# Inducing-point attention and two MoE layers: x loaded transposed, squares turned by VectorE, stacks built by DMA

**Profile.** How to read it: one execution, slowest core, us unless ns; L and a number is a source line. 1 busy time by engine, 2 the same in 40 slices (tenths; PEclk the granted TensorE clock), 3 DMA queues, 4 the chain that set the end, 5 groups by cost and what they waited for, 6 DMA issues and landing times.

```text
span 996.4 us, 12799 instructions
## 1 busy us (share of the span) xinstructions
PE 973.0 (98%) x4757; PEld 819.2 (82%) x4757; DVE 652.1 (65%) x1177; ACT 865.2 (87%) x1778; POOL 25.6 (3%) x38
## 2 busy tenths in 40 slices
PE   7689999999999999999999999999999999999998
PEld 4446888888888888888888888888888888888887
DVE  3277766667667666766766676676666667667654
ACT  3359999989999999999999999999999999999986
POOL 0080000000000000000000000000000000000000
PEclk9889999999999999999999999999999999999999
DMA  9700000000000000000000000000000000000000
GB/s 208 260 1 1 1 11 11 0 11 11 1 11 11 11 1 11 11 1 11 10 2 9 11 11 1 11 11 1 11 11 10 1 10 11 1 11 11 9 3 21
DMA packets 9689, 18.80 MB, mean 19 GB/s; under 512 B 835, under 2 KB 8515, under 8 KB 8635
## 3 DMA queue, kind: packets, MB, share of 16 engines
q1 hardware_dynamic: 9627, 17.98, 6.1%
HBM read 11.58 MB, written 6.39 MB: 18 GB/s over the span
## 4 chain that ended last, share of the span: by engine, by line
PE 93%; DMA 3%; ACT 2%; DVE 1%; SPq 1%; issue 0%; DVEq 0%
PE ps L539 9%; PE ps L519 9%; PE ps L518 9%; PE ps L541 9%; PE ps L517 9%; PE ps L540 9%; PE ps L474 9%; PE ps L476 9%; PE ps L475 9%; PE ps L490 9%; DMA x_blk<-x_blocks 3%; PE ps L452 1%; ACT leaky L611 1%; ACT relu_hi L612 1%; SPq L268 0%; PE ps L347 0%
## 5 line engine op out<-in xcount | busy, mean ns | idle before, releaser
L761 DVE TENSOR_TENSOR gelu_lo<-gelu,gelu_hi 128x480 fp32r<-128x480 f32 x416 | 273.7, 658 | 190.9 <-ACT gelu_hi L630 190.2
L740 DVE TENSOR_TENSOR relu_lo<-leaky,relu_hi 128x480 fp32r<-128x480 f32 x416 | 275.7, 663 | 104.6 <-ACT relu_hi L612 102.6
L629 ACT ACTIVATE gelu<-ps 128x480 f32<-128x480 f32 x416 | 240.0, 577 | 81.6 <-PE ps L541 80.1
L612 ACT ACTIVATE relu_hi<-ps 128x480 fp32r<-128x480 f32 x416 | 248.2, 597 | 0.0
L611 ACT ACTIVATE leaky<-ps 128x480 f32<-128x480 f32 x416 | 243.7, 586 | 1.3 <-PE ps L490 1.3
L630 ACT ACTIVATE gelu_hi<-ps 128x480 fp32r<-128x480 f32 x416 | 237.5, 571 | 0.0
L474 PE MATMUL ps<-relu_lo,w_out_hi 128*128 128x480 f32 x416 | 161.9, 389 | 0.5 <-DVE relu_lo L740 0.5
L539 PE MATMUL ps<-y_lo,w_in_hi 128*128 128x480 f32 x416 | 158.4, 381 | 0.4 <-ACT gelu_hi L630 0.4
L476 PE MATMUL ps<-relu_hi,w_out_hi 128*128 128x480 f32 x416 | 158.4, 381 | 0.0
L490 PE MATMUL ps<-a_stack,g_stack 128*128 128x480 f32 x416 | 158.0, 380 | 0.0
L475 PE MATMUL ps<-relu_hi,w_out_lo 128*128 128x480 f32 x416 | 158.0, 380 | 0.0
(11 more groups left out here) (85 smaller groups left out, 636.6 us busy)
## 6 DMA issues: line engine op xcount, KB each, us to landing
out_chunks<-out_sb SPq DMA_DIRECT2D x26, 240.0 KB, 2.0
x_blk<-x_blocks SPq DMA_DIRECT2D x4, 960.0 KB, 15.9
w_out_sb<-w_out SPq DMA_DIRECT2D x2, 1024.0 KB, 28.1
w_in_sb<-w_in SPq DMA_DIRECT2D x2, 1024.0 KB, 32.5
x_blk<-x_blocks SPq DMA_DIRECT2D x8, 240.0 KB, 5.4
x_t<-x_transposed SPq DMA_DIRECT2D x1, 960.0 KB, 22.4
x_blk<-x_blocks SPq DMA_DIRECT2D x1, 480.0 KB, 27.5
inducing_sb<-inducing_transposed SPq DMA_DIRECT2D x1, 16.0 KB, 1.8
```

The lines of the kernel that those rows point to most:

```text
L612: nc.scalar.activation(relu_hi[:, p % DEPTH, :], h1, ACT.Prelu, alpha=SLOPE).then_inc(relu_ready, 1)
L740: nc.vector.tensor_tensor(relu_lo[:, p % DEPTH, :], leaky[:, p % DEPTH, :], relu_hi[:, p % DEPTH, :].bitcast(fp32), ALU.subtract).then_inc ...
L761: nc.vector.tensor_tensor(gelu_lo[:, f % DEPTH, :], gelu[:, f % DEPTH, :], gelu_hi[:, f % DEPTH, :].bitcast(fp32), ALU.subtract).then_inc( ...
```

**Timings so far.**

- time, median of 3 runs: 1000.3 us (999.17 to 1000.55)
- profiled execution: 998.19 us, span 996.4 us
- TensorE matmul busy: 973.0 us (98%)
- ScalarE busy: 865.2 us (87%)
- VectorE busy: 652.1 us (65%)
- GpSimd busy: 25.6 us (3%)
- chain that ended last: PE 93%, DMA 3%, ACT 2%, DVE 1%, SPq 1%

**Task.**

```python
# x: 12480 tokens x 128, inducing: 32 x 128, w_in: 128 x 2048, w_out: 2048 x 128; all float32
def mab(q, kv):
    s = scale * (q @ kv.T)
    s = s - s.max(-1, keepdims=True)
    a = np.exp(s)
    a /= a.sum(-1, keepdims=True) + 1e-09
    return a @ kv
h = mab(inducing, x)                       # stage 1: 32 x 128
z = mab(x, h)                              # stage 2: 12480 x 128
u = z @ w_in1;  y = np.maximum(0.01 * u, u) @ w_out1
v = y @ w_in2;  out = (v * (1 / (1 + np.exp(-1.702 * v)))) @ w_out2
```

**Modification.** x is loaded only with channels on the partitions and turned to tokens in stage 1. The mass of stage 1 scales the fold matrix, and one matmul per part folds and turns h. The scores of chunk 0 are computed straight with tokens on the partitions; all others are turned by VectorE in squares of 32x32, exponentiated in the first 20 steps, normalised group by group, turned back, and laid into a_stack by 16 DMAs per chunk. relu_hi is made by VectorE from step 21 on, y_hi by ScalarE straight from PSUM. The banks, the loads and the places of the output copy are laid out anew. The core of the diff:

```diff
-        H1_BANK, H2_BANK, Y_BANK, OUT_BANK = (0, 1), (2, 3), (4, 7), (5, 6)
+        S2_BANK, H2_BANK, Y_BANK, OUT_BANK = 6, (2, 3), (4, 7), 5
...
+    SCORES_AT = ((0, 0), (0, 6), (0, 8), (0, 10), (0, 12), (0, 14), (1, 0))
+    EXP_AT = ((0, 3), (0, 9), (0, 11), (0, 13), (0, 15), (1, 1), (1, 3))
+    NORM_AT = ((0, 4),) + tuple((4 * g - 1, 2) for g in range(1, GROUPS))
+    HI_BY_ACT = TILES + LAG_IN2
...
 SyncE:
+            for i in range(CHUNKS + 2):
+                t = i - 2
+                if exists(t):
+                    sp.wait_ge(out_copied, t + 1)
+                    sp.dma_start(out_chunks[t, :, :], out_sb[:, t % 2, :]).then_inc(out_stored[t % 2], 16)
+                c = i + 1
+                if exists(c):
+                    g = c // 4
+                    first = c * BLOCK - GROUPS2[g][0]
+                    sp.wait_ge(stack_turned, 2 * (g + 1))
+                    if c >= 2:
+                        sp.wait_ge(h1_ready, (c - 1) * TILES)
+                    for s in range(4):
+                        for q in range(QUARTERS):
+                            source = (hi_t, lo_t)[s // 2]
+                            sp.dma_start(a_stack[s * M:(s + 1) * M, c % 2, q * BLOCK:(q + 1) * BLOCK].bitcast(fp32),
+                                         source[q * M:(q + 1) * M, first:first + BLOCK]).then_inc(stack_loaded[c % 2], 16)
...
 TensorE:
-                nc.tensor.matmul(ps[:, FOLD_BANK, 0:C + 1], fold[:, :], h_part[:, g, :],
-                                 start=(g == 0), stop=(g == len(GROUPS1) - 1))
-            nc.tensor.transpose(ps[:, HT_BANK, 0:128], h_rows[:, :], ident[:, :]).then_inc(ht_turned, 1)
+            for k in range(2):
+                nc.tensor.matmul(ps[:, HT_BANK, 0:128], h_part[:, k, :], fold_r[:, :], start=(k == 0), stop=False)
+            pe.wait_ge(h_added, GROUPS - 2)
+            nc.tensor.matmul(ps[:, HT_BANK, 0:128], h_part[:, 2, :], fold_r[:, :], start=False, stop=True).then_inc(ht_folded, 1)
...
+                last = nc.tensor.matmul(ps[0:BLOCK, FIRST_BANK, q * M:(q + 1) * M], x_t_q[:, q, 0:BLOCK], h_t[:, 0:M],
+                                        start=True, stop=True)
...
                         if p == 0:
-                            pe.wait_ge(stack_ready, i + 1)
+                            pe.wait_ge(stack_loaded[i % 2], 256 * stacks_before(i))
...
+                        out = ps[:, OUT_BANK, 0:TOK]
+                        if t >= 1 and f == 0:
+                            pe.wait_ge(out_copied, t)
...
-                    if p == STEP_STACK and exists(i + 1):
-                        turn_pack(i + 1, 1 - half)
...
 ScalarE:
+                        if n < HI_BY_ACT:
+                            nc.scalar.activation(leaky[:, p % DEPTH, :], h1, ACT.Prelu, alpha=SLOPE)
+                            nc.scalar.activation(relu_hi[:, p % DEPTH, :], h1, ACT.Prelu, alpha=SLOPE).then_inc(relu_ready, 1)
+                        else:
+                            nc.scalar.activation(leaky[:, p % DEPTH, :], h1, ACT.Prelu, alpha=SLOPE).then_inc(relu_ready, 1)
...
 VectorE, one step p of iteration i:
                         dve.wait_ge(relu_ready, n + 1)
+                        if n >= HI_BY_ACT:
+                            nc.vector.tensor_copy(relu_hi[:, p % DEPTH, :], leaky[:, p % DEPTH, :]).then_inc(relu_hi_ready, 1)
+                            dve.wait_ge(relu_hi_ready, n - HI_BY_ACT + 1)
                         nc.vector.tensor_tensor(relu_lo[:, p % DEPTH, :], leaky[:, p % DEPTH, :],
                                                 relu_hi[:, p % DEPTH, :].bitcast(fp32), ALU.subtract).then_inc(relu_split, 1)
-                    if p == STEP_OUT and exists(i - 2):
-                        dve.wait_ge(out_ready, i - 1)
-                        nc.vector.tensor_copy(out_sb[:, half, :], ps[:, OUT_BANK[half], 0:TOK]).then_inc(out_copied, 1)
...
                     if exists(t):
                         dve.wait_ge(gelu_ready, t * TILES + f + 1)
                         nc.vector.tensor_tensor(gelu_lo[:, f % DEPTH, :], gelu[:, f % DEPTH, :],
                                                 gelu_hi[:, f % DEPTH, :].bitcast(fp32), ALU.subtract).then_inc(gelu_split, 1)
+                    if p == STEP_OUT and exists(i - 2):
+                        t = i - 2
+                        dve.wait_ge(out_ready, t + 1)
+                        nc.vector.tensor_copy(out_sb[:, t % 2, :], ps[:, OUT_BANK, 0:TOK]).then_inc(out_copied, 1)
+                    for g in range(GROUPS):
+                        prepare_scores(g, since(SCORES_AT[g], i, p))
+                        normalise(g, since(NORM_AT[g], i, p))
```

More of the change, by code:

```diff
@@ L97, in attention_moe_kernel @@
[L97 to L104 removed]
+        peaks = sb("peaks", [128, GROUPS], fp32)
+        peak_bias = sb("peak_bias", [128, GROUPS], fp32)
@@ new lines, in attention_moe_kernel @@
+        probs = sb("probs", [BLOCK, 2, 4 * 128], fp32, early)
+        scores_t = sb("scores_t", [128, 2, WIDE], fp32, early)
+        early.close()
+        leaky = sb("leaky", [128, DEPTH, TOK], fp32)
+        relu_hi = sb("relu_hi", [128, DEPTH, TOK], fp32r)
+        relu_lo = sb("relu_lo", [128, DEPTH, TOK], fp32r)
+        sb("rest_of_stage1", [128, (2 * QUARTERS * 4 * C + 2 * 4 * 128 + 2 * WIDE) - 3 * DEPTH * TOK], fp32)
+        early = ExitStack()
+        w_out1_sb = sb("w_out1_sb", [128, HIDDEN], fp32, early)
@@ L218, in exists, with since, stacks_before, h1_bank @@
         def exists(chunk):
[L219 to L257, removed]
+            return 0 <= chunk < CHUNKS
+        def since(begin, i, p):
+            return (i - begin[0]) * TILES + p - begin[1]
+        def stacks_before(c):
+            return (c + 1) // 2
+        def h1_bank(n):
+            return n % 4 if n < TILES + 4 else n % 2
+        def h1_before(n):
+            return max((k for k in range(max(0, n - 8), n) if h1_bank(k) == h1_bank(n)), default=None)
         block = ctx.enter_context(nc.Block())
@@ L262, in _, with load_x @@
         def _(sp):
+            def load_x(g):
+                sp.dma_start(x_t_q[:, :, tokens(g)], x_t_dram[:, :, tokens(g)]).then_inc(x_loaded[g], 16)
             sp.dma_start(inducing_sb[:, :], inducing_transposed).then_inc(ind_loaded, 16)
[L264 to L274, removed]
+            for q in range(QUARTERS):
+                sp.dma_start(x_t_q[:, q, tokens(0)], x_t_dram[:, q, tokens(0)]).then_inc(x_quarter_loaded[q], 16)
@@ L351, in s1, with turn_x @@
-            def s1(g):
-                if g in X_T_LOADED:
-                    pe.wait_ge(x_t_loaded[g], 16)
-                if g >= 1:
-                    pe.wait_ge(exp1_ready, g)
-                for q in range(QUARTERS):
-                    if g not in X_T_LOADED:
-                        pe.wait_ge((x_t_even, x_t_odd)[q % 2], 2 * turned_before(g) + q // 2 + 1)
-                    last = nc.tensor.matmul(ps[q * M:(q + 1) * M, S1_BANK, 0:n_tokens(GROUPS1[g])], inducing_sb[:, :],
-                                            x_t_q[:, q, tokens(GROUPS1[g])], start=True, stop=True)
+            def turn_x(g, q):
+                if g == 0:
+                    pe.wait_ge(x_quarter_loaded[q], 16)
+                elif q == 0:
+                    pe.wait_ge(x_loaded[g], 16)
+                k = g * QUARTERS + q
+                if k >= len(X_BANK):
+                    before = k - len(X_BANK)
+                    pe.wait_ge((x_even_copied, x_odd_copied)[before % 2], before // 2 + 1)
+                for j in range(n_blocks(g)):
+                    t = (GROUPS1[g][0] + j) * BLOCK
+                    last = nc.tensor.transpose(ps[0:BLOCK, X_BANK[k % len(X_BANK)], j * C:(j + 1) * C],
+                                               x_t_q[:, q, t:t + BLOCK], ident[:, :])
+                last.then_inc(x_turned, 1)
@@ L361, in s1 @@
+            def s1(g):
+                if g >= 1:
+                    pe.wait_ge(x_loaded[g], 16)
+                if g >= 2:
+                    pe.wait_ge(exp1_ready, g - 1)
+                for q in range(QUARTERS):
+                    last = nc.tensor.matmul(ps[q * M:(q + 1) * M, S1_BANK[g % 2], 0:n_tokens(g)], inducing_sb[:, :],
+                                            x_t_q[:, q, tokens(g)], start=True, stop=True)
                 last.then_inc(s1_ready, 1)
             def turn_p1(g):
-                first, end = GROUPS1[g]
@@ L365, in turn_p1 @@
                 pe.wait_ge(exp1_ready, g + 1)
-                for b in range(first, end):
-                    last = nc.tensor.transpose(ps[0:BLOCK, P1_BANK, (b - first) * 128:(b - first + 1) * 128],
-                                               scores_t[:, b * BLOCK:(b + 1) * BLOCK], ident[:, :])
+                if g >= 1:
+                    pe.wait_ge(p1_copied, g)
+                for j in range(n_blocks(g)):
+                    last = nc.tensor.transpose(ps[0:BLOCK, P1_BANK, j * 128:(j + 1) * 128],
```

(250 more changed lines are left out.)

501 lines of the change are left out of this document (183 added, 318 removed).

**Outcome.** The edit cost 4.0% of the run time.

The changed kernel takes 1037.78 us (median of 4 runs, 1037.54 to 1043.17), the kernel before 999.73 us: a ratio of 1.0395 (95% interval 1.0359 to 1.0431). It is slower by 38 us, inside the forecast range.

What follows compares the result with a forecast made beforehand. The prediction took TensorE to bound the kernel from about 100 us on. It summed 1000.3 - 10 - 7 + 2 + 45 + 5 = 1035 us and said 1032 us, between 1010 and 1046 in 8 of 10 cases.

Steps and rivals of the forecast that it cites:

- TensorE bounds the steady part: From about 100 us on, TensorE has no idle time; only what it is spared or made to wait for counts.
- The size of the border: At 25 chunk borders TensorE waits 1.8 us for VectorE's copy of the one output bank: +45 us.
- Another 5 us where VectorE also normalises: In six chunks where VectorE also normalises, it runs late by perhaps another 0.9 us: +5 us.
- Transposes taken off TensorE: Four transposes of each chunk's stack, 0.41 us, are spared TensorE for 25 chunks: -10 us.
- The head: Ahead of the steady part: folding h in its transpose about -3 us, h_t to first leaky about -4 us.
- +2 us in chunk 0: VectorE's extra squares in the first chunk may give back 2 us.
- The other side: Copy ready in time, borders free, only transposes and head count: about 984 us; faster by over 0.2% had chance 0.10.
- The 3 us that the forecast took off its sum: Part of the lateness may overlap, so the sum of 1035 us was stated as 1032 us.
- The rivals: Set before the second-bank run: VectorE's added work or the stacks' 400 DMAs keep it above 1025 us; no chance given.

**Why the prediction was right.**

The main cause of the loss is the wait at each chunk border for the one bank that the layer-2 outputs are summed in. VectorE copies that bank behind gelu_lo, which itself waits for the gelu of the same step, so TensorE stands idle at 25 borders. Giving the outputs a second bank, with nothing else altered but the waits that belong to it, brought the changed kernel from 1037.8 to 992.0 us, 0.9% under the kernel before (0.9909, 0.9894 to 0.9924). Putting the one bank and the late copy alone into the kernel before raised it from 1000.95 to 1048.98 us; 46.9 us of that lie between its first and last output copy, where the wait is.

Point by point:

- *TensorE bounds the steady part, so a border's wait is lost for good.* Held. A chunk takes 36.64 us with the wait and 34.88 us with two banks, so a steady border costs 1.76 us. The trace puts the idle time at the first out matmul: 38.6 us in 25 waits, 48.7 us counted at the weight loads. Neither figure is the cost. The idle time of the matmul rows, 1.51 us at a border, begins at the end of the matmul ahead, which lies 0.16 us behind the next slot, and leaves out that the load, which otherwise runs beside the matmul ahead, waits too. The idle time of the loads, 1.91 us, begins while the matmul ahead still runs. The Trainium skill, "TensorE: Matmul & The Clock Gate" (Step-by-step: what each phase is for), says that matmuls stay in program order and only weight loads are pulled ahead. By that rule the other matmuls queued behind the wait could not fill it, and the trace agrees: the next one begins at 540.13 us, behind the waiting one at 539.81.
- *The size of the border, 45 us, from 1.8 us each.* Held, in part by luck. The forecast added the latest start of gelu_lo, its 0.66 us and the copy's 0.65 us from the rows of the kernel before; these rows give 1.70 us, rounded up to 1.8. In the changed kernel the first matmul came 1.66 us late, because the distance from the last in matmul to gelu_lo stayed the same (1.48 us before, 1.47 after). The lost overlap of the weight load, which the forecast didn't count, makes it 1.76 us, and the rounding covered that. At 24 borders this is 42.2 us. The last border cost 4.2 us instead: TensorE idled 2.38 us there and then ran below its full clock. Together that is 46.4 us; the second bank gave 45.7.
- *Another 5 us where VectorE also normalises.* This term came to nothing. The first 24 waits are 1.51 us each, the six borders with normalising among them; what exceeds 25 times 1.51 us in the 38.6 us is the last border, which has no normalising. Ahead of gelu_lo VectorE otherwise idles about 0.5 us for the gelu, and at a normalising border it had no such idle time (gelu_lo at 172.11 us, the copy at 172.69): the added work went into that slack. With the copy ahead of gelu_lo, where it has no such slack ahead of it, the lateness did show, 0.93 instead of 0.34 us.
- *Transposes taken off TensorE, -10 us.* Held: with two output banks a chunk takes 34.88 us, 0.38 us less than the 35.26 us of the kernel before, for 25 chunks 9.5 us.
- *The head, -7 us, and +2 us in chunk 0.* These two terms were far too small, and cancelled by luck: they measured -18.0 and +19.3 us. From h_t to the first leaky the chain is 4.0 us shorter, as forecast (11.5 to 7.5 us), and the folding ahead of h_t is 3.4 us shorter, forecast as 3 (4.4 to 1.0 us). But the folding began 10.6 us earlier (38.18 instead of 48.76 us), which the forecast put at nothing: it counted the bytes loaded, which are about as many (11.58 and 10.60 MB read in all), and not their rate, which rose from 207 to 348 GB/s in the first 25 us. TensorE's waits for loads of x fell from 13.0 to 4.3 us. Chunk 0 then took 19.3 us longer, not 2: net +1.3 us against -5. With two banks for the scores, chunk 0 shrank by 9.6 us in one run, so about half of what it gave back is the ring in which TensorE's scores wait for VectorE's turning, VectorE for relu_hi, and ScalarE for TensorE (11.8, 17.3 and 20.5 us in the changed kernel). In that stretch the granted clock averaged 0.80, between the levels of 1.2 and 2.4 GHz, where the kernel before had 1.00. A group of scores took 1.82 us right after an idle time of 3.03 us (granted clock 0.59 from 60.0 to 67.3 us), the next 1.01 us (1.00 from 67.3 to 69.3). What the lower clock cost chunk 0 in all was not measured.
- *The other side, 984 us if the border cost nothing.* With the border's wait gone the kernel took 992.0 us; the forecast for that case missed by 8 us, most of it what chunk 0 gave back of the head.
- *The total.* It came out near because errors cancelled: the head and chunk 0 were about 6 us worse than forecast, the normalising borders 5 us better. The 3 us that the forecast took off its sum because lateness might overlap have no row behind them, and no run shows such an overlap.

The rivals were VectorE's added work and the 400 small DMAs that lay out the stacks. They fell with the second bank: VectorE's busy time (758 us, 760 in the changed kernel) and the 400 DMAs were there in that run too, and the period sank below that of the kernel before. With one bank and the copy ahead of gelu_lo the kernel took 1011.9 us, so 25.9 us were due to the place and 19.8 us to the bank. The Trainium skill, "PSUM — Partial Sum Buffer" (Summary: rules for kernel authors), advises reading one bank while matmuls run on a different one. The run with two banks does that and was 45.7 us faster; what one bank cost here is the program's own wait for the copy, since no run let a matmul write the bank that was being read.

**What to carry to other kernels.**

When a change frees or takes a bank, follow each accumulation's handover: last matmul, copy, first matmul of the next, and find the copy's place in its engine's queue, above all what stands ahead of it and waits for a later matmul. Where one engine is full, an idle time at each round is paid in full (here 1.76 us at each of 24 borders), and most of it can be summed beforehand from the rows of one round. The last round needs its own look: with less other work around it, the same wait cost 4.2 us. An earlier start is worth only what the next stage can take up; read that stage's own limit before counting it.

**What the runs showed of the hardware.**

The loads ran faster than the forecast allowed for. In the first 25 us the kernel before moved 207 GB/s with the DMA engines busy 0.95 of the time, the changed kernel 348 GB/s at 0.93; a 960 KB piece landed in 15.9 us (median) as blocks of 120 partitions, in 11.3 us transposed on 128. That is no proof for the transposed form: in the kernel before, one transposed 960 KB piece landed in 22.4 us, issued behind eleven pieces of x. Pieces, runs of bytes and order differ together between the two, and no run here took them apart, so which of them it is stays open.

At the last border of the changed kernel TensorE stood idle for 2.38 us. Behind that the granted clock was 0.72 from 1011 to 1017 us, and the first matmuls were 0.40 us apart, the level of 1.2 GHz; from 1014.9 us on they were 0.22 us apart again. Behind the 24 waits of 1.51 us the granted clock stayed at 1.00. With two banks, where that wait is gone, it was 1.00 from 969 to 975 us, around the same border.
